# Seven half-width products per chunk pair, in a form of four sums, in both feed-forward stages

## The edit

Stage 1 takes the seven products too, for its 11 tiles of 512; the tile of 384 goes first, in the old way. In both stages the block form is another: four sums of the left blocks (S1 to S4) and four of the right (T1 to T4), of which T2 depends on T1 and T4 on T2; three raw right blocks (B11, B21, B22) and the four T are split into high and low. In stage 1, VectorE does for a pair in order: square the odd chunk, form T1 and T3, T2, T4, subtract the raw low parts, subtract the low parts of the sums, and only then begins the next pair; ScalarE squares the even chunk. The pieces of the norm, and what fetches weights for stage 2, hang on certain pairs. `x_raw` has one buffer instead of two. The recombination by GpSimd now comes in stage 1 too, ahead of the norm.

```diff
+SPLIT = (B11, B21, B22, T1, T3, T2, T4)
@@ ScalarE, stage 1
+            def tile1(t, buf, last=False):
+                for p in range(PAIRS1):
+                    s, n, slot = F1 * t + 2 * p, pair1(t, p), p % 2
+                    odd_relu(t, p)
+                    if p == 4:
+                        ss_high(t - 1)
+                    if p == 5:
+                        root(t - 1, bank[0])
+                    act.wait_ge(odd_squared, n + 1)
+                    act.wait_ge(even_squared, n + 1)
+                    raw_high(s, slot)
...
+                        m_out1(t - 1)
+                    if p + 1 < PAIRS1:
+                        even_relu(t, p + 1)
...
+                    sums_high(n, slot)
+                    if p + 1 < PAIRS1:
+                        even_square(t, p + 1)
...
+                    if p == 2:
+                        y_square(t - 1)
+                    if p == 3:
+                        x_high(TILE, t + 1, 1 - buf)
+            def raw_high(s, slot):
+                act.wait_ge(hidden_used, s - 2)
+                act.activation(right_hi[:, slot, 0:RAW, :], right_raw[:, B11:B22 + 1:B21 - B11, :], ACT.Copy).then_inc(hidden_hi_done, 1)
+            def sums_high(n, slot):
+                act.wait_ge(right_summed, 3 * (n + 1))
+                act.activation(right_hi[:, slot, RAW:, :], right_raw[:, T1:T4 + 1, :], ACT.Copy).then_inc(hidden_hi_done, 1)
@@ VectorE
+            def right_sums(n):
+                raw = right_raw
+                dve.tensor_tensor(raw[:, T1:T3 + 1, :], raw[:, B12:B22 + 1:B22 - B12, :], raw[:, B11:B12 + 1, :],
+                                  ALU.subtract).then_inc(right_summed, 1)
+                dve.wait_ge(right_summed, 3 * n + 1)
+                dve.tensor_tensor(raw[:, T2, :], raw[:, B22, :], raw[:, T1, :], ALU.subtract).then_inc(right_summed, 1)
+                dve.wait_ge(right_summed, 3 * n + 2)
+                dve.tensor_tensor(raw[:, T4, :], raw[:, B21, :], raw[:, T2, :], ALU.subtract).then_inc(right_summed, 1)
+            def right_lows(s, n, slot):
+                dve.wait_ge(hidden_hi_done, s + 1)
+                dve.tensor_tensor(right_lo[:, slot, 0:RAW, :], right_raw[:, B11:B22 + 1:B21 - B11, :],
+                                  f32(right_hi[:, slot, 0:RAW, :]), ALU.subtract).then_inc(hidden_lo_done, 1)
+                dve.wait_ge(right_summed, 3 * (n + 1))
+                dve.wait_ge(hidden_hi_done, s + 2)
+                dve.tensor_tensor(right_lo[:, slot, RAW:, :], right_raw[:, T1:T4 + 1, :],
+                                  f32(right_hi[:, slot, RAW:, :]), ALU.subtract).then_inc(hidden_lo_done, 1)
             def tile1(t):
...
+                for p in range(PAIRS1):
+                    s, n = F1 * t + 2 * p, pair1(t, p)
+                    dve.wait_ge(hidden_lo_done, s)
+                    dve.wait_ge(act_done, s + 2)
+                    dve.scalar_tensor_tensor(out=right_raw[:, B21:B22 + 1:B22 - B21, :], in0=halves(bank[(2 * p + 1) % BANKS][:, :]),
+                                             scalar=0.0, in1=halves(act_out[:, 1, :]),
+                                             op0=ALU.max, op1=ALU.mult).then_inc(odd_squared, 1)
+                    dve.wait_ge(odd_squared, n + 1)
+                    dve.wait_ge(even_squared, n + 1)
+                    right_sums(n)
+                    right_lows(s, n, p % 2)
+                    if p in (5, 6):
+                        reciprocal_half(t - 1, p - 5)
+                    if known(t, PIECE_TILES + 1) and p in (2, 4):
...
+                        piece_high(PIECES_AT_ONCE * (t - 1) + (2, 4).index(p))
@@ TensorE
+            def seven_products(a11, a12, a22, sums, s, p, pairs):
...
                 pe.wait_ge(hidden_lo_done, s + 1)
+                add(P1, a11, b11, opens=True)
+                add(P2, a12, b21)
+                add(P3, sums[S4], b22, opens=True).then_inc(hidden_used, 1)
+                pe.wait_ge(hidden_lo_done, s + 2)
+                add(P5, sums[S1], t1, opens=True)
+                add(P7, sums[S3], t3, opens=True)
+                add(P6, sums[S2], t2)
+                add(P4, a22, t4).then_inc(hidden_used, 1)
+            def tile1(t, buf, last=False):
+                for p in range(PAIRS1):
+                    ahead = p + LAG_PAIRS
+                    for f in range(2 * ahead, 2 * ahead + 2):
+                        if f < F1:
+                            up1(t, f, buf)
+                        elif not last:
+                            up1(t + 1, f - F1, 1 - buf)
...
+                    if p == 3:
+                        pe.wait_ge(act_done, F1 * t + 2 * p + 3)
+                        square_sum(t - 1, bank[0])
+                    products1(t, p)
```

More of the change, by code:

```diff
@@ L39 @@
 LAG1, LAG2 = 3, 2
+LAG_PAIRS = 2
 BANKS = 4
-CHUNK_PAIRS = F2 // 2
+PAIRS1, PAIRS2 = F1 // 2, F2 // 2
 HALF_TILE = TILE // 2
[L43 to L46, removed]
+B11, B12, B21, B22 = 0, 1, 2, 4
+T1, T3, T2, T4 = range(5, 9)
+SPLIT = (B11, B21, B22, T1, T3, T2, T4)
+RAW = len(SPLIT) - 4
+S1, S2, S3, S4 = range(4)
+A11, A12, A22, A21 = range(4)
+X, P1, P2, P3, P4, P5, P6, P7 = range(8)
 SLOTS = 4
 PIECE = 768
-PIECES_AT_ONCE = 3
+PIECES_AT_ONCE = 2
 NORM_EPS, SUM_EPS, RMS_EPS = 1e-6, 1e-9, 1e-6
@@ L81, in columns, with width1, columns1 @@
         return dram[:, :, bass.ds(t * TILE, width(t))]
+    def width1(t):
+        return LAST_WIDTH if isinstance(t, int) and t == 0 else TILE
+    def columns1(dram, t):
+        first = TOKENS - LAST_WIDTH if isinstance(t, int) and t == 0 else (t - 1) * TILE
+        return dram[:, :, bass.ds(first, width1(t))]
     with ExitStack() as ctx:
@@ L109, in build @@
         with ExitStack() as late:
[L110 to L119 removed]
+            sbuf("under_left_raw2", [P, PAIRS2, 2, DC, P], F32, late)
@@ new lines, in build @@
+            y_sq = sbuf("y_sq", [P, DC, TILE], F32, late)
+            rinv = sbuf("rinv", [P, TILE], F32, late)
+            ss_split = sbuf("ss_split", [P, TILE], F32R, late)
+        wo1_hi = sbuf("wo1_hi", [P, 4, PAIRS1, P], F32R)
+        wo1_lo = sbuf("wo1_lo", [P, 4, PAIRS1, P], F32R)
+        with ExitStack() as early:
+            win_hi = sbuf("win_hi", [P, DC, FF1], F32R, early)
+            win_lo = sbuf("win_lo", [P, DC, FF1], F32R, early)
+        with ExitStack() as late:
+            hidden2_hi = sbuf("hidden2_hi", [P, SLOTS, TILE], F32R, late)
+            left_hi2 = sbuf("left_hi2", [P, PAIRS2, 4, P], F32R, late)
+            left_lo2 = sbuf("left_lo2", [P, PAIRS2, 4, P], F32R, late)
@@ new lines, in build @@
+        left_hi1 = sbuf("left_hi1", [P, PAIRS1, 4, P], F32R)
+        left_lo1 = sbuf("left_lo1", [P, PAIRS1, 4, P], F32R)
+        with ExitStack() as early:
+            qk_raw = sbuf("qk_raw", [P, QK_SLOTS, 2, GROUP, D], F32, early)
+        with ExitStack() as early:
+            left_sum1 = sbuf("left_sum1", [P, PAIRS1, 4, P], F32, early)
+            hidden1_hi = sbuf("hidden1_hi", [P, SLOTS, TILE], F32R, early)
+            hidden1_lo = sbuf("hidden1_lo", [P, SLOTS, TILE], F32R, early)
+        wg_hi = sbuf("wg_hi", [P, DC, FF2], F32R)
@@ L203, in build @@
         w1_product, w1_hi_done, w1_lo_done = sem("w1_product"), sem("w1_hi_done"), sem("w1_lo_done")
-        x_loaded = [sem(f"x_loaded{i}") for i in range(2)]
+        x_loaded = sem("x_loaded")
         x_hi_done, x_lo_done = sem("x_hi_done"), sem("x_lo_done")
@@ L225, in build, with hidden_count, pair1, pair2 @@
         W1_PARTS = CUTS * DC
-        PIECE_TILES = len(pieces) // PIECES_AT_ONCE
+        PIECES1 = sum(1 for piece in pieces if piece[3] is not None)
+        PIECE_TILES = PIECES1 // PIECES_AT_ONCE
         UNROLLED = (PIECE_TILES + 2) // 2
+        COMBINED1 = TILES - 1
         m_psum = y_psum[:, :, :, :].rearrange("p a c (h n) -> p (a c h) n", h=2)
         y_quarters = y[:, :, :].rearrange("p c (h n) -> p (c h) n", h=2)
-        left_parts = [slice(L5, L2 + 1), slice(L1, L1 + 1), slice(L6, L6 + 1), slice(L7, L7 + 1)]
+        def hidden_count(t, f):
+            return F1 + F2 * t + f
+        def pair1(t, p):
+            return PAIRS1 * (t - 1) + p
+        def pair2(t, p):
+            return PAIRS1 * COMBINED1 + PAIRS2 * (t - 1) + p
+        def halves(tile):
+            return tile.rearrange("p (h n) -> p h n", h=2)
+        def wo1_cut(tile, n, shift):
+            half, quadrant = divmod(n, 4)
+            pairs = slice(half * PAIRS1 // 2, (half + 1) * PAIRS1 // 2)
+            return tile[:, (quadrant + shift) % 4, pairs, :].rearrange("p n d -> p (n d)")
         def known(n, below):
@@ L250, in load_group, with load_x @@
                     sp.dma_start(qk_raw[:, slot, 1, 0:n, :], k_blocks[:, at, :]).then_inc(qk_loaded[slot], 16)
[L252 to L256, removed]
+            def load_x(source, n):
+                if not known(n, 1):
+                    sp.wait_ge(x_lo_done, DC * n)
+                w = source.shape[-1]
+                sp.dma_start(x_raw[:, :, 0:w], source).then_inc(x_loaded, 16)
```

(187 more changed lines are left out.)

500 lines of the change are left out of this document (240 added, 260 removed).

## What the kernel has to compute

```python
def _attn_ref(q, k, v, tau):                       # q, k, v: 1 x 6016 x 256
    qn = q / (np.linalg.norm(q, axis=1, keepdims=True) + 1e-06)
    kn = k / (np.linalg.norm(k, axis=1, keepdims=True) + 1e-06)
    s = kn.transpose(0, 2, 1) @ qn / tau           # 256 x 256
    a = np.exp(s - s.max(-1, keepdims=True))
    a /= a.sum(-1, keepdims=True) + 1e-09
    return v @ a

def _moe_ref(x, w_in, w_out):                      # 256 -> 2048 -> 256   (stage 1)
    h = np.maximum(x @ w_in, 0.0)
    return h * h @ w_out

def _moe2_ref(x, w_gate, w_val, w_out, rms_g):     # 256 -> 1536 -> 256   (stage 2)
    xn = x / np.sqrt(np.mean(x * x, axis=-1, keepdims=True) + 1e-06) * rms_g
    g = xn @ w_gate
    return (g * (1.0 / (1.0 + np.exp(-g))) * (xn @ w_val)) @ w_out

def reference(**inputs):                           # all float32
    return _moe2_ref(_moe_ref(_attn_ref(...)), ...)
```

## Where the time went without the edit

| | |
|---|---|
| time, median of 3 (range) | 1145.38 us (1144.81 to 1145.64) |
| the profiled execution: its own time, its span | 1145.22 us, 1143.4 us |
| TensorE matmul busy (share of the span) | 1138.0 us (100%) |
| VectorE / ScalarE / GpSimd busy | 716.9 (63%) / 587.9 (51%) / 300.2 us (26%) |
| chain of work that ended last | PE 99% |
| granted TensorE clock | 1.00 |
| mean of VectorE ReLU-times-input (512 columns, stage 1) | 695 ns |
| mean of VectorE subtraction of 768 columns | 951 ns |
| mean of ScalarE ReLU of 512 columns / copy to fp32r of 1024 | 596 / 1046 ns |
| mean of ScalarE squares of y for the norm: 64x1024, 64x512, 64x512 | 1045, 632, 613 ns |

### One profiled run, no edit

One profiled execution on the slowest core, in us unless ns is written; L12 is line 12 of the kernel. 1 busy time (PEld: TensorE's weight loads), 2 busy tenths in 40 slices (PEclk: granted clock), 3 DMA queues, 4 the chain that ended last, 5 costly groups with the idle time before them and its releaser, 6 DMA issues.

```text
span 1143.4 us, 15653 instructions
## 1 busy us (share of the span) xinstructions
PE 1138.0 (100%) x5706; PEld 980.6 (86%) x5706; DVE 716.9 (63%) x959; ACT 587.9 (51%) x858; POOL 300.2 (26%) x239
## 2 busy tenths in 40 slices
PE   9999999999999999999999999999999999999999
PEld 8788888888888888888988888888888888888898
DVE  6875666656556555556655766767666676766663
ACT  6765565555565654655644444434444444444443
POOL 0000563553342243243332121112211112111120
PEclk9999999999999999999999999999999999999999
DMA  9610022021011011011020201101011010100000
GB/s 365 253 59 1 1 79 79 1 79 38 1 37 38 1 37 37 0 33 36 3 92 1 69 1 37 38 1 37 0 37 37 0 37 0 37 32 0 19 1 33
DMA packets 21265, 48.10 MB, mean 42 GB/s; under 512 B 1888, under 2 KB 3936, under 8 KB 20832
## 3 DMA queue, kind: packets, MB, share of 16 engines
q1 hardware_dynamic: 20640, 46.93, 11.5%
q10 hardware_dynamic: 576, 0.52, 0.1%
HBM read 35.13 MB, written 12.32 MB: 41 GB/s over the span
## 4 chain that ended last, share of the span: by engine, by line
PE 99%; DVE 0%; ACT 0%; issue 0%; POOL 0%; ACTq 0%; POOLq 0%
PE bank L875 19%; PE bank L876 19%; PE bank L877 19%; PE y_psum L877 8%; PE y_psum L876 8%; PE y_psum L875 8%; PE y_psum L1033 4%; PE y_psum L1032 4%; PE y_psum L1031 4%; PE bank L882 3%; PE bank L887 0%; PE y_psum L1001 0%; DVE q_rnorm L711 0%; ACT y L602 0%; ACT expd L483 0%
## 5 line engine op out<-in xcount | busy, mean ns | idle before, releaser
L744 DVE SCALAR_TENSOR_TENSOR bank<-bank,act_out 128x512 f32<-128x512 f32 (+1 forms) x192 | 131.3, 684 | 198.5 <-ACT act_out L509 198.5
L509 ACT ACTIVATE act_out<-bank 128x512 f32<-128x512 f32 (+1 forms) x192 | 112.7, 587 | 172.0 <-PE bank L877 167.2
L875 PE MATMUL y_psum<-hidden_hi,wo_hi 128*128 128x512 f32 (+1 forms) x432 | 165.1, 382 | 0.0
L877 PE MATMUL y_psum<-hidden_hi,wo_lo 128*128 128x512 f32 (+1 forms) x432 | 165.1, 382 | 0.0
L876 PE MATMUL y_psum<-hidden_lo,wo_hi 128*128 128x512 f32 (+1 forms) x432 | 165.0, 382 | 0.0
L829 DVE TENSOR_TENSOR right_raw<-bank,act_out 128x512 f32<-128x512 f32 x120 | 82.8, 691 | 105.9 <-PE bank L877 92.7
L876 PE MATMUL bank<-x_lo,w_hi 128*128 128x512 f32 (+1 forms) x384 | 147.6, 385 | 0.0
L877 PE MATMUL bank<-x_hi,w_lo 128*128 128x512 f32 (+1 forms) x384 | 147.6, 384 | 0.0
L875 PE MATMUL bank<-x_hi,w_hi 128*128 128x512 f32 (+1 forms) x384 | 147.6, 384 | 0.0
L360 POOL TENSOR_TENSOR x_lo<-x_raw,x_hi 128x512 fp32r<-128x512 f32 (+1 forms) x48 | 65.7, 1388 | 300.8 <-ACT x_hi L479 300.8
L748 DVE TENSOR_TENSOR hidden_lo<-bank,hidden_hi 128x512 fp32r<-128x512 f32 (+1 forms) x192 | 130.6, 680 | 7.9 <-DVE bank L744 0.4
(11 more groups left out here) (136 smaller groups left out, 2193.0 us busy)
## 6 DMA issues: line engine op xcount, KB each, us to landing
x_raw<-vT SPq DMA_DIRECT2D x11, 512.0 KB, 4.3
normalised_x<-y SPq DMA_DIRECT2D x11, 512.0 KB, 3.0
x_raw<-normalised_x SPq DMA_DIRECT2D x11, 512.0 KB, 4.1
outT<-y SPq DMA_DIRECT2D x11, 512.0 KB, 3.0
qk_raw<-q SPq DMA_DIRECT2D x9, 512.0 KB, 8.7
qk_raw<-k SPq DMA_DIRECT2D x9, 512.0 KB, 10.0
win_raw<-w_in SPq DMA_DIRECT2D x4, 512.0 KB, 11.0
qk_raw<-w_out SPq DMA_DIRECT2D x2, 1024.0 KB, 12.4
```

The costliest lines, as they stand in the source:

```text
L509: act.activation(act_out[:, f % 2, 0:w], bank[f % BANKS][:, 0:w], ACT.Relu).then_inc(act_done, 1)
L744: dve.scalar_tensor_tensor(out=pre, in0=pre, scalar=0.0, in1=act_out[:, f % 2, 0:w], op0=ALU.max, op1=ALU.mult).then_inc(hidden_done, 1)
L875: pe.matmul(out, left[0], right[0], start=start, stop=False)
L877: return pe.matmul(out, left[1], right[0], start=False, stop=stop)
```

## A guess before measuring

It took a VectorE-ScalarE loop with the norm's work to bound stage 1: about 48 us a tile against 43.8, +46 us over eleven tiles, about +50 with weight pieces and first tile, giving 1194 us, range 1158 to 1215.

## Timing with the edit

Change in run time: +14.1%.

The changed kernel takes 1306.08 us (median of 4, 1305.57 to 1307.28) against 1145.47 us before: a ratio of 1.1405, 95% interval 1.1385 to 1.1425. The profiled execution took 1305.57 us, its span 1303.4 us.

A forecast was written before the change was run, and what follows sets the result against it.

The forecast's parts named there:

- The gain on TensorE: Stage 1: 12 long and 21 short matmuls a pair, 5.25 us for 5.47; alone about 19 us back over 88 pairs.
- The bare loop of VectorE and ScalarE: Stage 1, each pair: operations of 4.58 us, with six handovers about 5.0 us, just under TensorE's 5.25.
- The norm's work inside the loop: Stage 1, each tile: reciprocals, seven-plane copy, squares of y, split of x, 8.5 us; some 7.5 to 8 not hidden.
- the durations of VectorE's operations: Stage 1, each pair: square 0.70 us, T1 and T3 0.77, T2 0.42, T4 0.42, low part 1.22, from rows 2.
- the weight pieces: Stage 1: they add about 1.6 us in each of four tiles.
- The form change in stage 2: Stage 2 keeps its matmul count and has room on the other engines; no change in time expected.

## Looking back

### Why the prediction was wrong

The direction was right, and so was the loop it named: stage 1 stops being bound by TensorE and is bound by a loop of VectorE and ScalarE with the norm's work in it. But 1194 us was forecast, with 1215 as the upper bound, and 1306 us measured. The larger part of the loss has a cause that the forecast did not name, GpSimd's work beside VectorE's.

**The gain on TensorE, right.** The prediction had 5.25 us a pair in place of 5.47, 42.0 us a tile in place of 43.8. With GpSimd's work and the norm's narrowed to 16 columns in nine stage 1 tiles, TensorE is busy without a gap and a tile takes 42.2 us against 43.75.

**The bare loop of VectorE and ScalarE, forecast at 5.0 us a pair, right.** In the changed kernel a pair with GpSimd beside its start alone took 5.03 us, from the square at 387.93 us to the next at 392.96, and 4.7 to 4.8 us with the normalisation narrowed. That is shorter than TensorE's 5.25, as the 42.2 us tile shows.

**The norm's work inside the loop, about right.** Forecast were 7.5 to 8 us of a tile not hidden, and a tile of 48 us. With GpSimd's work narrowed but the norm left on ScalarE and VectorE, a tile takes 46.6 us, 8.2 more than eight bare pairs of 4.8. Some 1 us of that is GpSimd's low part of the square sums, left at full width, beside which one sum took 1.66 us in place of 0.69. Narrowing the norm on ScalarE and VectorE too took 46.9 us off the kernel, 5.2 us in each of nine tiles; no more, since TensorE's 42 us are then the bound.

**The step that failed: the durations of VectorE's operations were taken as if GpSimd stood still.** The forecast summed the loop as 0.70 us for the square, 0.77 + 0.42 + 0.42 for the sums, 1.05 for ScalarE's high part and 1.22 for VectorE's low part, and put nothing for GpSimd's work beside them. In stage 1 of the changed kernel the sums of 256 columns take 969 and 636 ns in the mean, the sum of 512 takes 939, the low parts 1086 and 1430 ns. Against their durations with no GpSimd work beside them (0.43, 0.43, 0.69, 0.95, 1.23 us in the timeline of the same kernel) that is 0.54 + 0.21 + 0.25 + 0.14 + 0.20 = 1.34 us a pair, 10.7 us a tile: the 9.1 us between the forecast tile of 48 us and the measured 57.1, and a little more.

**The main cause, shown:** VectorE operations with two operands in SBUF are held up by GpSimd operations that read SBUF, and the change put five such operations per pair on VectorE, most of them on the path that ends last, beside GpSimd's norm and its recombination of the seven products. With GpSimd's work but for the low part of the square sums and the weight pieces narrowed to 16 columns in nine of the eleven wide tiles, the kernel took 1220.5 us in place of 1306.1. Narrowing the six operations of the normalisation alone, for which nobody waits, gave 1267.0 us; replacing those six by fills that only write gave 1267.3, the same. Between the kernel of 1267.0 us and that of 1220.5 us a tile's time and VectorE's busy time fell by the same 4.8 us, so that it is VectorE's own durations that came back. Moving one operand of VectorE's subtraction from PSUM to SBUF in the kernel before raised that operation from 691 to 870 ns.

The Trainium skill, "SBUF — State Buffer", section "Who interferes with whom", states just this: a VectorE instruction with two SBUF inputs contends with a GpSimd instruction that reads SBUF, and not with one that only writes it. The runs agree in both halves (39.0 us came back with narrowed operations, 38.8 with fills). The same section of the Trainium skill calls the shared port pair "an exclusive lock"; the trace agrees where a sum of 0.43 us took 1.40 us: the GpSimd operation that was running ended at 439.40 us, and the sum 0.28 us later, at 439.68. The next sum ended 0.28 us behind the next GpSimd operation too (440.86 and 440.58).

**The account.** A tile lost 9.5 us to GpSimd's work (85.6 / 9) and 5.2 us to the norm in the loop (46.9 / 9), and won 1.6 on TensorE. Carried over from nine to eleven tiles, as an estimate: 105 + 57 - 17 = 145 us. The step into stage 2 adds 8.8 us, with a wait of 4.84 us for the last store of stage 1 in it. Some 7 us of the 160.6 are left. About 5 of them fit the weight pieces: three of the four tiles that have them take 58.6 to 58.9 us, from a pair's square to the same square of the next tile, and the six after them 56.3 to 57.3; the forecast had 1.6 us a tile for them. No run tried that or the start of stage 1 apart.

**TensorE's clock** was granted at 0.91 over a tile of the changed kernel. In the sixth pair TensorE had stood 3.6 us waiting for ScalarE's root, and then ran twelve matmuls at 0.50, the lower of its two levels, 1.2 GHz: 5.29 us, on the path that ends last. That pair took 8.17 us, and 6.90 in the tile with the normalisation narrowed, where the clock in it was 1.00. So the low clock costs about 1.3 us of such a tile, within the 9.5; it is a part of the loss and not its main cause. It came with the waits: with the normalisation alone narrowed 39 us came back while the clock was still 0.93 in a tile, and with nearly all of GpSimd's work narrowed it is 1.00.

**The form change in stage 2** costs nothing, as forecast: 47.88 us a tile before and after.

### What to carry to other kernels

Before work is moved onto VectorE, look at where its operands lie and what GpSimd does meanwhile: here an operation with one operand in PSUM kept its duration, and one with two in SBUF could take more than three times as long (1.40 us for 0.43) beside GpSimd operations that read SBUF. A duration measured where GpSimd does little (17% busy in stage 2 of the kernel before) does not hold where it is busy for 46% of the time, as in the changed stage 1. A group whose mean stands above its shortest instance already says so: in the kernel before one of the two sums of 512 columns took 774 ns in the mean and 691 at the shortest, the other 863 and 681. And work on GpSimd that reads SBUF is not free merely because nobody waits for it.

### What the runs showed that was not expected

The hold-up works both ways: GpSimd's scaling of y, 1293 ns in the kernel before, takes 2041 ns beside VectorE's new chain, and 1534 ns in the kernel before when only VectorE's subtraction got its second operand from SBUF. GpSimd fills of 1024 columns (955 ns) left no mark on VectorE at all. Two operands in SBUF are not the whole condition, either: VectorE's scaling of a weight piece, which reads 768 columns from SBUF and one factor per partition, took 0.61 us at the shortest, but 2.17 us in the changed kernel at 188.93 us, beside a GpSimd subtraction that reads SBUF and ran from 188.01 to 190.67 us.
